# Strassen's seven products for the gate and value projections, and the row-sum inverse on another engine

**Profile.** One profiled execution on the slowest core, in us unless ns is written; L12 is line 12 of the kernel. 1 busy time (PEld: TensorE's weight loads), 2 busy tenths in 40 slices (PEclk: granted clock), 3 DMA queues, 4 the chain that ended last, 5 costly groups with the idle time before them and its releaser, 6 DMA issues.

```text
span 1258.2 us, 23852 instructions
## 1 busy us (share of the span) xinstructions
PE 1220.9 (97%) x9008; PEld 1135.1 (90%) x9008; DVE 538.5 (43%) x1160; ACT 453.5 (36%) x889; POOL 278.2 (22%) x257
## 2 busy tenths in 40 slices
PE   5899999999999999999999999999999999999998
PEld 4666666666899999999999999999999999999997
DVE  6899999987462222222222226332221212122221
ACT  5787778787532121212122134322121212111120
POOL 4667667665340000000000015320000000000000
PEclk9999999999999999999999999999999999999999
DMA  5355555453421010110101033411001010101011
GB/s 127 99 131 128 132 127 129 119 131 84 112 68 39 2 38 4 34 38 0 38 0 38 0 105 109 130 34 39 15 24 38 0 38 0 38 0 38 0 20 19
DMA packets 114776, 71.05 MB, mean 56 GB/s; under 512 B 62641, under 2 KB 99505, under 8 KB 114737
## 3 DMA queue, kind: packets, MB, share of 16 engines
q1 hardware_dynamic: 114576, 70.21, 21.9%
q10 hardware_dynamic: 160, 0.30, 0.1%
HBM read 47.48 MB, written 14.16 MB: 49 GB/s over the span
## 4 chain that ended last, share of the span: by engine, by line
PE 87%; DVE 6%; issue 4%; ACT 1%; POOL 1%; DMA 0%; SPq 0%; DVEq 0%; POOLq 0%
PE psum L616 16%; PE psum L617 16%; PE psum L618 16%; PE psum L631 8%; PE psum L633 8%; PE psum L632 8%; PE psum L524 5%; PE psum L495 5%; PE psum L545 3%; DVE row_sum_eps L882 3%; DVE probs L873 2%; PE psum L550 1%; ACT probs_t L716 1%; POOL probs L1016 1%; PE psum L574 0%
## 5 line engine op out<-in xcount | busy, mean ns | idle before, releaser
L616 PE MATMUL psum<-xs_hi,w_hi_a 128*128 128x288 f32 x1024 | 303.1, 296 | 0.0
L617 PE MATMUL psum<-xs_lo,w_hi_a 128*128 128x288 f32 x1024 | 302.1, 295 | 0.0
L618 PE MATMUL psum<-xs_hi,w_lo_a 128*128 128x288 f32 x1024 | 301.1, 294 | 0.0
L957 DVE TENSOR_TENSOR h_raw<-silu,psum 128x288 f32<-128x288 f32 x192 | 87.2, 454 | 481.7 <-PE psum L618 462.0
L787 ACT ACTIVATE silu<-psum 128x288 f32<-128x288 f32 x192 | 79.1, 412 | 542.3 <-PE psum L618 542.2
L631 PE MATMUL psum<-h_hi,wo_hi 128*128 128x288 f32 x768 | 227.1, 296 | 0.0
L633 PE MATMUL psum<-h_hi,wo_lo 128*128 128x288 f32 x768 | 226.5, 295 | 0.0
L632 PE MATMUL psum<-h_lo,wo_hi 128*128 128x288 f32 x768 | 226.2, 294 | 0.0
L618 PEld LDWEIGHTS psum<-xs_hi,w_lo_a 128*128 128x128 f32 x1024 | 192.9, 188 | 0.0
L616 PEld LDWEIGHTS psum<-xs_hi,w_hi_a 128*128 128x128 f32 x1024 | 191.9, 187 | 0.4 <-issue 0.4
L617 PEld LDWEIGHTS psum<-xs_lo,w_hi_a 128*128 128x128 f32 x1024 | 192.3, 188 | 0.0
(11 more groups left out here) (68 smaller groups left out, 1564.1 us busy)
## 6 DMA issues: line engine op xcount, KB each, us to landing
k_raw<-kT SPq DMA_DIRECT2D x30, 288.0 KB, 4.5
q_stack<-q_split SPq DMA_DIRECT2D x60, 144.0 KB, 2.5
w_raw<-wg SPq DMA_DIRECT2D x24, 256.0 KB, 4.1
w_raw<-wv SPq DMA_DIRECT2D x24, 256.0 KB, 4.7
w_raw<-wo SPq DMA_DIRECT2D x24, 256.0 KB, 2.8
x_raw<-x SPq DMA_DIRECT2D x8, 576.0 KB, 4.2
y<-sq_y SPq DMA_DIRECT2D x8, 576.0 KB, 3.3
x_raw<-y SPq DMA_DIRECT2D x8, 576.0 KB, 4.1
```

Of the source, the lines that this page charges most:

```text
L616: pe.matmul(dst, w_hi, xs_hi[:, k, :], start=(k == 0), stop=False)
L617: pe.matmul(dst, w_hi, xs_lo[:, k, :], start=False, stop=False)
L618: mm = pe.matmul(dst, w_lo, xs_hi[:, k, :], start=False, stop=(k == KT - 1))
L957: dve.tensor_tensor(h_raw[:, f % 2, :], silu[:, f % 2, :], psum[:, V_BANK + f % 2, 0:CH], ALU.mult).then_inc(s_h, 1)
```

**Starting point.**

| What | Value |
|---|---|
| time, median of 3 | 1259.76 us (1259.61 to 1260.71) |
| the profiled execution, its own time | 1260.06 us |
| span of the profile | 1258.2 us |
| TensorE matmul busy | 1220.9 us (97%), 9008 instructions |
| VectorE, ScalarE, GpSimd busy | 538.5 us (43%), 453.5 us (36%), 278.2 us (22%) |
| gate and value matmuls (L616 to L618) | 4608 of 288 columns |
| output matmuls (L631 to L633) | 2304 of 288 columns |
| chain that ended last | PE 87%, DVE 6%, issue 4% |
| load of x_raw, 576 KB, issue to landing | 4.2 us |
| store of y, 576 KB, issue to landing | 3.3 us |

**Computes.**

```python
scores = scale * np.matmul(q, k.transpose(0, 1, 3, 2))
thresh = np.max(scores, axis=-1, keepdims=True) - tau
scores = np.where(scores >= thresh, scores, -1000000000.0)
scores = scores - np.max(scores, axis=-1, keepdims=True)
attn = np.exp(scores)
attn = attn / (np.sum(attn, axis=-1, keepdims=True) + 1e-09)
x = np.matmul(attn, v)                 # to 2304 tokens x 512
# layer 1: w_gate, w_val 512 x 1536, w_out 1536 x 512
rms = np.sqrt(np.mean(x * x, axis=-1, keepdims=True) + 1e-06)
xn = x / rms * rms_g
g = xn @ w_gate
silu = g * (1.0 / (1.0 + np.exp(-g)))
y = silu * (xn @ w_val) @ w_out
# layer 2: the same on y with weights of its own, without the normalisation
```

**Patch.** Gate and value are computed in units of 256 features on chunks of 768 tokens (three chunks a layer). A unit's product is a 2 by 2 by 2 block product with blocks of 256 features, 384 tokens and 256 channels in halves of 128 features; it is made of seven block products (Strassen's form as Winograd has it) instead of eight. Input blocks and their four sums are made once a chunk by VectorE; weight blocks and their four sums are made by GpSimd in the first chunk of each layer, split, written to DRAM (w_parts, 1.75 MB for each half unit) and read back into a ring of three in the other two chunks. Products alternate between two banks; ScalarE or VectorE reads each before the bank is written again, and VectorE adds the partial results. The output matmuls of the unit before stand between the products, with 512 and 256 columns in layer 1 and 512 in layer 2, over six banks. The output weights are loaded and split again for every unit. Layer 2's result leaves in token order, so its transposes on VectorE go. In attention, weight splitting goes except for two half units at the end, and the inverse of the row sums moves from VectorE (add, reciprocal) to GpSimd (add, power of -1).

```diff
+HT = 384
+CT = 2 * HT
+CHUNKS = NTOK // CT
+FU = FF // (2 * P)
+LAST = 2 * CHUNKS - 1
+UNITS = 2 * CHUNKS * FU
+RING = 3
...
+FACTOR = (0, 4, 1, 5, 3, 2, 6)
+OPENS = (0, 1, 4, 5)
+VECTOR_LO, POOL_LO = (0, 2, 4, 6), (1, 3, 5)
+T_READY = {1: 6, 3: 4, 4: 2, 5: 8}
...
+PLACES = ({"first": (-1, -1, -1, -1, 2, 3, 5, 6), "middle": (2, 3, 5, 6, 8, 9, 11, 12),
+           "norm": (2, 4, 5, 8, 10, 14, 14, 14), "last": (3, 5, 8, 9, 10, 11, 13, 13)},
+          {"first": (-1, -1, -1, -1, -1, -1, 2, 3, 4, 5, 6, 7), "middle": tuple(range(2, 14)),
+           "last": (3, 5, 7, 8, 9, 10, 11, 12, 12, 13, 13, 13)})
...
+        w_parts = nc.dram_tensor("w_parts", (4 * FU, P, 7 * 2 * 2 * P), F32, kind="Internal").ap()
...
+        w_ring = sb("w_ring", [P, RING, 7, 2, 2 * P], F32R)
+        w_raw = sb("w_raw", [P, 2, KT, 2 * P], F32)
+        w_sum = sb("w_sum", [P, 4, 2, P], F32)
...
+            def spill(half):
+                sp.wait_ge(s_w_lo, 4 * (part_number(half) + 1))
+                src = w_ring[:, half % RING, :, :, :].rearrange("p i a n -> p (i a n)").bitcast(F32)
+                sp.dma_start(w_parts[part_number(half)], src).then_inc(s_spill[half % RING], 16)
...
+            def fill(half):
+                old = half - RING
+                sp.wait_ge(s_prod, half_done(old))
+                if made(old):
+                    sp.wait_ge(s_spill[old % RING], 16 * uses(old, made))
+                source = half - (half // (2 * FU)) % CHUNKS * 2 * FU
+                sp.wait_ge(s_spill[source % RING], 16 * uses(source, made))
+                dst = w_ring[:, half % RING, :, :, :].rearrange("p i a n -> p (i a n)").bitcast(F32)
+                sp.dma_start(dst, w_parts[part_number(half)]).then_inc(s_fill[half % RING], 16)
...
+            def bank_free(q):
+                if q >= 2:
+                    where, count = emptied[q - 2]
+                    pe.wait_ge(where, count)
+            def product(U, a, pos):
+                K, u = divmod(U, FU)
+                q = slot(U, a, pos)
+                half = 2 * U + a
+                bank_free(q)
+                if pos == 0 and made(half):
+                    pe.wait_ge(s_w_lo, 4 * (part_number(half) + 1))
+                if pos == 0 and loaded(half):
+                    pe.wait_ge(s_fill[half % RING], 16 * uses(half, loaded))
+                if u == 0 and a == 0 and pos in VECTOR_LO:
+                    pe.wait_ge(s_x_lo_v, 8 * K + 2 * VECTOR_LO.index(pos) + 2)
+                if u == 0 and a == 0 and pos in POOL_LO:
+                    pe.wait_ge(s_x_lo_p, 6 * K + 2 * POOL_LO.index(pos) + 2)
+                dst = psum[:, q % 2, 0:HT]
+                fresh = pos in OPENS
+                for k in range(2):
+                    w_hi = w_ring[:, half % RING, FACTOR[pos], 0, k * P:(k + 1) * P]
+                    w_lo = w_ring[:, half % RING, FACTOR[pos], 1, k * P:(k + 1) * P]
+                    x_hi, x_lo = xs[:, pos, 0, k, :], xs[:, pos, 1, k, :]
+                    pe.matmul(dst, w_hi, x_hi, start=(fresh and k == 0), stop=False, skip_group_check=True)
+                    pe.matmul(dst, w_hi, x_lo, start=False, stop=False, skip_group_check=True)
+                    mm = pe.matmul(dst, w_lo, x_hi, start=False, stop=(k == 1), skip_group_check=True)
+                mm.then_inc(s_prod, 1)
+                if (a, pos) in ((0, 0), (0, 2), (1, 0)):
+                    emptied.append((s_from_act, from_act(U, a, pos)))
+                else:
+                    emptied.append((s_from_dve, from_dve(U, a, pos)))
...
+                places = ((psum[:, O_BANK + d, 0:512], slice(0, 512), True),
+                          (psum[:, O_BANK + KT + d // 2, d % 2 * 256:d % 2 * 256 + 256], slice(512, CT), d % 2 == 0))
+                for dst, tok, opens in places:
+                    fresh = u == 0 and f == 1 and opens
+                    pe.matmul(dst, w_hi, h_hi[:, slot_h, f, tok], start=fresh, stop=False, skip_group_check=True)
+                    pe.matmul(dst, w_hi, h_lo[:, slot_h, f, tok], start=False, stop=False, skip_group_check=True)
+                    mm = pe.matmul(dst, w_lo, h_hi[:, slot_h, f, tok], start=False,
+                                   stop=(u == FU - 1 and f == 0), skip_group_check=True)
...
+            def result_2(U, block):
+                u, slot_h = U % FU, U % 2
+                f, t = BLOCKS_2[block]
+                pe.wait_ge(s_h_lo, 4 * U + block // 3 + 1)
+                dst, tok = psum[:, O_BANK + t, 0:DM], slice(t * P, (t + 1) * P)
+                hi, lo = h_hi[:, slot_h, f, tok], h_lo[:, slot_h, f, tok]
+                pe.matmul(dst, hi, wo_hi[:, slot_h, f, :], start=(u == 0 and block < 6), stop=False,
+                          skip_group_check=True)
...
+            for U in range(UNITS):
+                results_at(U, -1)
+                for a in range(2):
+                    for pos in range(7):
+                        product(U, a, pos)
+                        results_at(U, 7 * a + pos)
+                if U < (CHUNKS - 1) * FU and U % FU == 2:
+                    sums_next(U)
+                if U < (CHUNKS - 1) * FU and U % FU == 3:
+                    spread_next(U)
+                results_at(U, 14)
+            for block in range(len(BLOCKS_2)):
...
+            def first_copy(U, a):
+                act.wait_ge(s_prod, slot(U, a, 0) + 1)
+                if U > 0:
+                    act.wait_ge(s_from_dve, from_dve(U - 1, a, 3))
+                act.activation(first_sum[:, a, :], psum[:, slot(U, a, 0) % 2, 0:HT],
+                               ACT.Copy).then_inc(s_from_act, 1)
...
-            def inverse(s, par, batch):
-                a, b = (0, TL + 1) if batch == 0 else (TL + 1, TILES)
-                cols = slice(par * TILES + a, par * TILES + b)
-                dve.wait_ge(s_mask, TILES * s + b + SLOTS)
-                dve.tensor_scalar(row_sum_eps[:, cols], row_sum[:, cols], EPS_SUM, None,
-                                  ALU.add).then_inc(s_sum_eps, 1)
-                dve.wait_ge(s_sum_eps, 2 * s + batch + 1)
-                dve.reciprocal(row_inv[:, cols], row_sum_eps[:, cols]).then_inc(s_inv, 1)
...
+            def difference(K, n):
+                which, k = divmod(n, 2)
+                if n == 0:
+                    if K < CHUNKS:
+                        dve.wait_ge(s_xn, 2 * (K + 1))
+                    else:
+                        dve.wait_ge(s_x, x_loads(K))
+                    if K > 0:
+                        dve.wait_ge(s_x_hi, 7 * K)
+                        dve.wait_ge(s_x_lo_p, 6 * K)
+                if n in (4, 6):
+                    dve.wait_ge(s_diff, 8 * K + n)
+                b11, b12, b21, b22 = (factor(i)[:, k, :] for i in (0, 1, 2, 6))
+                t1, t2, t3, t4 = (factor(i)[:, k, :] for i in (4, 1, 3, 5))
+                to, a, b = ((t1, b12, b11), (t3, b22, b12), (t2, b22, t1), (t4, b21, t2))[which]
+                dve.tensor_tensor(to, a, b, ALU.subtract).then_inc(s_diff, 1)
...
+            def sum_two(U, a):
+                dve.wait_ge(s_from_act, from_act(U, a, 0))
+                dve.wait_ge(s_prod, slot(U, a, 1) + 1)
+                add(two_sum[:, a, :], first_sum[:, a, :], U, a, 1).then_inc(s_from_dve, 1)
+            def sum_three(U, a):
+                dve.wait_ge(s_prod, slot(U, a, 3) + 1)
+                add(three_sum[:, a, :], first_sum[:, a, :], U, a, 3).then_inc(s_from_dve, 1)
+            def quadrant(U, a, i):
+                to = (silu, h_raw)[a][:, i, :]
+                dve.wait_ge(s_prod, slot(U, a, 3 + i) + 1)
+                if i < 3:
+                    dve.wait_ge(s_from_dve, from_dve(U, a, 3))
+                    add(to, three_sum[:, a, :], U, a, 3 + i).then_inc(s_from_dve, 1)
...
+            def hidden_rest(U, i):
+                dve.wait_ge(s_silu, 3 * U + i)
+                dve.wait_ge(s_from_dve, from_dve(U, 1, 3 + i))
+                dve.tensor_tensor(h_raw[:, i, :], silu[:, i, :], h_raw[:, i, :], ALU.mult).then_inc(s_h, 1)
...
+            def inverse(s, par, batch):
+                a, b = (0, TL + 1) if batch == 0 else (TL + 1, TILES)
+                cols = slice(par * TILES + a, par * TILES + b)
+                pool.wait_ge(s_mask, TILES * s + b + SLOTS)
+                hold(pool)
+                pool.tensor_scalar(row_sum_eps[:, cols], row_sum[:, cols], EPS_SUM, 1.0,
+                                   ALU.add, ALU.mult).then_inc(s_sum_eps, 1)
+                pool.wait_ge(s_sum_eps, 2 * s + batch + 1)
+                hold(pool)
+                pool.tensor_tensor(row_inv[:, cols], row_sum_eps[:, cols],
+                                   minus_one[:, 0:1].to_broadcast([P, b - a]), ALU.pow).then_inc(s_inv, 1)
...
+            def part_sums(half):
+                n = part_number(half)
+                raw = w_raw[:, n % 2, :, :]
+                a11, a12, a21, a22 = raw[:, 0:2, 0:P], raw[:, 2:4, 0:P], raw[:, 0:2, P:2 * P], raw[:, 2:4, P:2 * P]
```

(239 more changed lines are left out.)

728 lines of the change are left out of this document (381 added, 347 removed).

**After the run.** Run time went down by 1.5%.

The changed kernel takes 1241.99 us (median, 1236.98 to 1243.39) against 1260.06 us for the kernel before, a ratio of 0.985 (0.9829 to 0.9871): 18 us faster where 92 us were forecast.

A forecast was written before the change was run, and what follows sets the result against it. TensorE was taken to bound the gated layers, with TensorE and ScalarE close behind VectorE in attention. 1260 - 85 (layers) - 28 (attention) + 23 (stalls, start, end) = 1170 us; predicted 1168 us, range 1140 to 1205 us.

The forecast's parts named there:

- Columns set the time of TensorE: Gated layers: matmul time goes by columns, 0.458 ns each, so the layers fall from 912 to 836 us, saving 76 us.
- the fixed part of each matmul: Gated layers: an estimated 12 ns or so of each matmul is fixed, so fewer matmuls save up to 20 us more.
- 85 us of saving: Gated layers: the saving taken for TensorE from fewer columns and fewer matmuls together.
- most products would wait for their reader: Gated layers, feared slower case: two banks expose a reader, about 0.15 us on each of 504 products, 76 us.
- weight reads would run late: Gated layers, feared slower case: weight reads late by 1.2 us on 24 units, 29 us; with reader waits about 1275 us.
- 1.8 us a pair from moving the inverse, 28 us: Attention: taking the inverse off VectorE saves 1.8 us for each of 16 pairs, 28 us.
- 12 us for VectorE's stretch by GpSimd: The 12 units making weight blocks: VectorE operations reading only SBUF stretch, 1 us of stalls a unit, 12 us lost.
- VectorE follows the products in general: Gated layers: VectorE's 18 operations take 10 us in a unit of about 23 us, so it keeps up.
- 6 us for the first unit and the change of stage together: Start of layers: no output matmuls between the first unit's products, and waits for input differences, 6 us lost.
- the attention step: Attention: the saving of 28 us counted for moving the inverse from VectorE to GpSimd.
- 5 us together with the last unit's output: End of the kernel: the last unit's output and a larger last store cost 5 us.

**Why the prediction was wrong.**

The forecast was 1168 us, with 1140 to 1205 us as its range. The kernel took 1241.99 us, 1.5% less than before. The forecast gave 0.95 to a clearly faster kernel and 0.01 to one that takes about the same time; at a margin of 2% it is the second that came.

**The main cause.** TensorE's products in the gated layers became cheaper as they should: before, 6912 matmuls 133 ns apart took 919 us; after, 36 units of 23.2 us would take 835 us, 84 us less. But in the layers TensorE now waits for other engines, where before it never did (the trace of the kernel before shows no such wait there), and most of the saving goes there and into the way to the layers: they took 926 us before and 892 us after, and the first product came 17 us later behind the last pair of heads. Three of these losses were taken out one by one, and then together. With GpSimd's work on the weight blocks left out the kernel took 1218.06 us (23.9 us less). With four output blocks put behind the second product of a chunk instead of ahead of the first it took 1231.86 us (10.1 us less). With ScalarE's squares three tiles later in the last step of attention it took 1231.65 us (10.3 us less). With all three it took 1199.73 us, 42.3 us less.

**Columns set the time of TensorE: right, but the fixed part of each matmul was not there.** The prediction took 0.458 ns a column, with perhaps 12 ns fixed in each matmul, and 85 us of saving. The undisturbed unit of 50,688 columns takes 23.2 us, which is 0.458 ns a column. At the traced starts matmuls of 256, 288, 384 and 512 columns stand 117, 133, 175 and 233 ns apart (medians), nearly in proportion, which leaves 1 or 2 ns fixed and not 12. That 84 us came out is in part luck: by columns alone the forecast would have been 76 us, and the rest came because the layers before had 919 us of these matmuls, not the 912 us counted. The fear that most products would wait for their reader (76 us) and that weight reads would run late (29 us) did not come true: the middle chunk of layer 2 runs with 216 GB/s of DMA and TensorE busy for 139.5 of 139.8 us.

**1.8 us a pair from moving the inverse, 28 us: the first step that failed.** The long add (2.0 us for five columns) was on the chain, and the prediction took nearly all of it for gain. The chain names who ended last, not how far behind the next one is. TensorE was busy for 171.6 of 180 us of attention before. With the inverse alone on GpSimd the kernel took 1254.95 us, 5.1 us less, the period of a pair went from 18.54 to 18.2 us, and VectorE's freed 2 us a pair turned into idle time. This step is 23 us of the miss.

**12 us for VectorE's stretch by GpSimd: the mechanism was right in the main, the size was not.** The forecast counted 1 us in each of 12 units. Leaving that work out saved 23.9 us: 13.8 us in the first chunk of layer 1, 4.5 us in that of layer 2, and 6.2 us ahead of the first product. In the first chunk h_lo, with two inputs in SBUF, takes 1088 ns beside this work and 677 ns without it; the sum that reads PSUM takes 555 and 554 ns. The prediction priced the units and forgot the start of the layers, where VectorE's diagonals (2.4 us longer beside this work) and input differences (1.7 us) run with TensorE waiting, behind an inverse root that GpSimd's own queue delays by 1.2 us. It also priced layer 1 like layer 2. Only layer 1 normalises, which gives VectorE more to do, but that this makes the difference between 13.8 and 4.5 us was not tested. The Trainium skill, "SBUF — State Buffer", section "SBUF: two separate sides", says that the port pair that VectorE and GpSimd share is an exclusive lock, which a VectorE operation with two SBUF inputs meets against a GpSimd operation that reads SBUF, and that the loser waits for the whole instruction. By that rule the sums that read PSUM go free, and the runs agree: h_lo goes from 677 to 1088 ns when GpSimd does this work, the sum that reads PSUM from 554 to 555 ns.

**VectorE follows the products in general: right in the steady part, and the step that hid two failures.** The prediction added up VectorE's 18 operations (10 us in a unit of 23 us) and asked whether the sum fits. It does: the middle units of layer 2 lose nothing. It never followed the order of the queues at chunk ends and at the change of stage. At a chunk end VectorE has the splits of the next input between the operations that lead to h_lo, and TensorE has four output blocks that need h_lo ahead of products that need nothing: it waited 4.7 us, until 500.4 us, and 4.7 us at two more ends. Three of VectorE's operations on the way (two splits into h_lo and one product of h_raw) took 1.35 us each there and 0.55 us in an undisturbed unit, while GpSimd split input blocks; so a part of this stall too is stretch, which was not taken out. At the end of attention ScalarE stood 4.9 us for the load of x_raw with exponentials and copies behind it, and TensorE stood 6.2 us with it. The forecast had 6 us for the first unit and the change of stage together; the way from the split of the last pair's keys (k_stack) to the first product alone grew by 17 us.

**What the clock takes on top was not in the sum.** Before, the mean granted clock was 0.998; after, it was 0.983. Behind the three stalls at chunk ends the windows show means of 0.72, 0.83 and 0.69, which is 1.2 GHz for part of them and 2.4 GHz for the rest, and 0.53 from 297 to 304 us. Where the stall was shortened, the same places show 1.00. So two products of about 1 us, put into a stall of 4.7 us, gave back 2.4 to 4.4 us at each chunk end, and cutting the wait of 6.2 us at the end of attention to 1.7 us brought the first product 8.5 us forward. Of the 57 us that the layers take above 835 us, TensorE is idle for 33 us; the other 24 us are, by difference, the matmuls of the normalisation (some 6 us) and matmuls further apart than in an undisturbed unit.

**What stays open.** With the three losses out, 1199.73 us is still 32 us above the forecast, which even had 12 us in it for work that this kernel leaves out. 23 us of it is the attention step. The rest was not isolated: in that kernel's trace the layers take 862.5 us against 835 us for 36 undisturbed units, and the way from the last split of keys to the first product is 50.8 us against 45.2 us before. It shows waits for inputs in the first unit, two shorter waits at each chunk end and the normalisation of the next chunk. The tail behind the last matmul, for which the forecast had 5 us together with the last unit's output, grew by 0.8 us. At the very start the changed kernel's third k_stack split comes 3 us later than before (41.6 against 38.6 us), behind three loads of 512 KB that now stand ahead of q_stack; that is read from the trace alone.

**What to carry to other kernels.**

When one engine is full from end to end, less work for it pays only if every other queue can follow at every place: check the sum of work for the steady part, and walk the order of each queue once for the seams (first unit, chunk end, change of stage). Put the work that needs a late result behind work whose inputs are ready. An operation that is long because of a neighbour, on a chain whose main engine is 95% busy, is worth at most the slack of that engine and not its own length.

**What the runs showed of the hardware that was not expected.**

- A pause of 4.7 us of TensorE was followed by a stretch at half the full clock each time that it occurred at a chunk end (means of 0.72, 0.83 and 0.69), and waits of 1.6 and 0.7 us in its place by none (1.00). But in the first chunk of layer 1 a wait of 1.4 us, until 416.5 us, was followed by a mean of 0.85 from 410 to 420 us. In the kernel with the four output blocks moved, which is the same up to there, the same wait of 1.4 us (until 415.5 us) came with a mean of 1.00 in this window. So the length of one wait alone does not tell whether the clock falls. The first five units, alike in the two kernels, took 130.7 us in the one trace and 128.8 us in the other.
- A power of -1 of five columns takes GpSimd 1.18 us, where the reciprocal took VectorE 0.19 us. It seems to cost nothing here: the chain that ended last between 120 and 195 us of the changed kernel has no GpSimd in it.
- VectorE's operations of 384 columns take 0.55 us in an undisturbed unit whether they read PSUM or SBUF alone. Beside GpSimd's weight blocks those that read SBUF alone take up to 1.09 us (mean of h_lo), those that read PSUM stay at 0.55 us.
